# Moving the second chunk's inverse steps within the first chunk's pairs, and a copy from VectorE to ScalarE

## The diff under test

ACT copies the rest of the low scores behind its own part, for pairs 0 to 4, and DVE's calls for these pairs go. DVE's inverse steps of chunk 1 have four places per pair in place of five: the first is right behind the first right sides instead of behind `mask_ur`, and the one at the pair's end goes. In pair 1 three steps run, between the two masks, where eight ran at the pair's end; pairs 2 and 3 run 29 and 30 where they ran 28 each. What is left runs before pair 4, 4 steps where it was 2.

```diff
--- before.py
+++ after.py
@@ -983,6 +983,12 @@
             act.activation(low[block_of(0), :, :, :, :].rearrange("p s j q t -> p s (j q) t"),
                            score_pair[block_of(0), :, 0:4 * LOW].rearrange("p s (k t) -> p s k t", k=4), ACT.Copy)\
                 .then_inc(low_saved, 1)
+            if p <= PPC:
+                for b in range(1, NB - 1):
+                    ins = act.activation(low[block_of(b), :, :, :, BLK * b:LOW].rearrange("p s j q t -> p s (j q) t"),
+                                         score_pair[block_of(b), :, 0:4 * LOW]
+                                         .rearrange("p s (k t) -> p s k t", k=4)[:, :, :, BLK * b:LOW], ACT.Copy)
+                ins.then_inc(low_rest_saved, 1)
 
         def save_natural(p, j):
             act.wait_ge(kbn_full[j], p + 1)
@@ -1243,14 +1249,13 @@
             mask_scores(0, 1)
             prepare(7)
             prepare(8)
-            save_low_rest(0)
             prepare(9)
             inverse_steps(0, INV_STEPS)
 
         def pair(p):
             i = prepared_in(p)
             finish = p > 0 and not drained(p - 1)
-            steps = {1: (0, 0, 0, 0, 8), 2: (6, 6, 6, 4, 6), 3: (6, 6, 6, 4, 6)}.get(p, (0, 0, 0, 0, 0))
+            steps = {1: (0, 0, 0, 3), 2: (10, 7, 7, 5), 3: (9, 8, 8, 5)}.get(p, (0, 0, 0, 0))
 
             def some(k):
                 inverse_steps(1, steps[k])
@@ -1263,6 +1268,7 @@
                 save_right_side(p, 1, 0)
             else:
                 sides(0)
+            some(0)
             for k in i[:1]:
                 scan(k, 0)
                 scan(k, 1)
@@ -1270,7 +1276,6 @@
                     invert_decay(k)
             if finish:
                 mask_ur(p - 1)
-            some(0)
             sides(1)
             if p < 2:
                 prepare(i[1])
@@ -1299,9 +1304,8 @@
             update_state(p)
             if p > 1 and i:
                 invert_half(i[1], 1)
-            if p + 1 < NP:
+            if PPC < p + 1 < NP:
                 save_low_rest(p + 1)
-            some(4)
 
         def make_gap(c, f):
             dve.wait_ge(th_ready, c * NF1 + f + 1)
```

## What the kernel has to compute

```python
for t in range(S):
    kt, vt, rt = (k[:, :, t], v[:, :, t], r[:, :, t])
    wt, at, bt = (w[:, :, t], a[:, :, t], b[:, :, t])
    y[:, :, t] = np.einsum('bhd,bhde->bhe', rt, state)
    Sa = np.einsum('bhde,bhe->bhd', state, at)
    state_decay = state * wt[:, :, None, :] - np.einsum('bhd,bhe->bhde', Sa, bt)
    state = state_decay + np.einsum('bhd,bhe->bhde', vt, kt)
...
h = x @ w_in
g = h - np.tanh(h)
return (g @ w_out).astype(np.float32)
...
for e in range(E):
    h = np.maximum(x @ w1[e], 0.0)
    out += p[:, e:e + 1] * (h @ w2[e])
```

## Baseline

| what | value |
|---|---|
| median of 3 runs | 1584.03 us (1583.99 to 1585.2) |
| profiled execution: its time, its span | 1583.9 us, 1582.2 us |
| busy, share of the span: PE, DVE, ACT, GpSimd (POOL) | 93%, 52%, 25%, 23% |
| granted TensorE clock, mean of the core | 0.976 |
| chain that ended last: PE, DVE, issue, DMA | 82%, 12%, 2%, 2% |

### Its profile

The page is one execution under the profiler, slowest core; times in us unless marked ns, Lnnn a source line. Parts: engine busy times, 40 slices in busy tenths (PEclk is TensorE's granted clock), DMA queues, the critical chain, the costliest instruction groups (busy, mean ns, idle before and its releaser), DMA issues.

```text
span 1582.2 us, 37807 instructions
## 1 busy us (share of the span) xinstructions
PE 1464.7 (93%) x15888; PEld 1279.0 (81%) x15888; DVE 828.8 (52%) x1458; ACT 398.8 (25%) x814; POOL 367.9 (23%) x313
## 2 busy tenths in 40 slices
PE   3388789999999999999969999999999999999998
PEld 2266678878878977977858889999999999999997
DVE  8879668777777876944113333333333333333333
ACT  1022334333333333333323221111111111111111
POOL 6111545333333332312334302020020202020000
PEclk9977799999999999999989999999999999999999
DMA  8254683164065064030030311001010101000011
GB/s 199 72 141 126 184 209 93 52 172 125 17 179 153 1 160 119 1 89 20 1 108 1 101 57 35 1 0 36 0 37 0 36 0 36 0 0 0 0 50 50
DMA packets 85707, 105.29 MB, mean 67 GB/s; under 512 B 13330, under 2 KB 65554, under 8 KB 85578
## 3 DMA queue, kind: packets, MB, share of 16 engines
q1 hardware_dynamic: 84226, 102.75, 24.2%
q10 hardware_dynamic: 1352, 0.66, 0.2%
HBM read 74.24 MB, written 29.13 MB: 65 GB/s over the span
## 4 chain that ended last, share of the span: by engine, by line
PE 82%; DVE 12%; issue 2%; DMA 2%; ACT 1%; POOL 1%; SPq 1%; POOLq 0%; DVEq 0%; ACTq 0%
PE banks L1605 22%; PE banks L1615 21%; PE banks L895 10%; PE banks L904 9%; PE banks L659 3%; DVE tmp L1156 2%; DVE ld L1153 2%; PE banks L777 2%; PE banks L739 2%; DVE nvmak L1213 2%; PE banks L722 2%; PE banks L752 1%; PE banks L731 1%; PE banks L781 1%; PE banks L632 1%
## 5 line engine op out<-in xcount | busy, mean ns | idle before, releaser
L1605 PE MATMUL banks<-x2t,u 128*128 (+1 forms) x1536 | 376.7, 392 | 0.0
L1615 PE MATMUL banks<-u,hid 128*128 128x320 f32 x2304 | 362.5, 309 | 0.0
L1615 PEld LDWEIGHTS banks<-u,hid 128*128 128x128 f32 x2304 | 349.8, 188 | 13.0 <-issue 0.9
L1709 DVE SCALAR_TENSOR_TENSOR hid<-banks,hid 128x512 fp32r<-128x512 f32 x192 | 132.8, 692 | 404.4 <-ACT hid L1695 404.4
L1605 PEld LDWEIGHTS banks<-x2t,u 128*128 128x128 f32 x1536 | 282.4, 188 | 52.7
L1695 ACT ACTIVATE hid<-banks 128x512 fp32r<-128x512 f32 x192 | 114.9, 598 | 564.8 <-PE banks L1605 564.8
L895 PE MATMUL banks<-xt,wi 128*128 128x512 f32 x768 | 195.4, 398 | 14.2 <-POOL xt L1392 13.2
L904 PE MATMUL banks<-wo,hid 128*128 128x320 f32 x1152 | 183.5, 310 | 2.0 <-POOL hid L1397 1.6
L904 PEld LDWEIGHTS banks<-wo,hid 128*128 128x128 f32 x1152 | 174.5, 188 | 10.8 <-POOL hid L1397 3.9
L895 PEld LDWEIGHTS banks<-xt,wi 128*128 128x128 f32 x768 | 141.1, 190 | 42.8 <-POOL xt L1392 13.4
L1397 POOL TENSOR_TENSOR hid<-shared,hid 128x512 fp32r<-128x512 f32 x96 | 124.5, 1297 | 210.6 <-ACT hid L1068 210.6
(11 more groups left out here) (128 smaller groups left out, 1523.6 us busy)
## 6 DMA issues: line engine op xcount, KB each, us to landing
scaled_operands<-made SPq DMA_DIRECT2D x76, 192.4 KB, 3.7
kb<-scaled_operands SPq DMA_DIRECT2D x44, 192.0 KB, 3.7
made<-kbaw SPq DMA_DIRECT2D x38, 192.0 KB
made<-kbaw SPq DMA_DIRECT2D x41, 144.0 KB
raw<-w SPq DMA_DIRECT2D x8, 640.0 KB, 5.9
lam<-scaled_operands SPq DMA_DIRECT2D x44, 96.8 KB, 2.8
at<-scaled_operands SPq DMA_DIRECT2D x44, 96.0 KB, 2.9
raw<-w SPq DMA_DIRECT2D x8, 512.0 KB, 4.3
```

The source lines that it names most:

```text
L1605: mm = pe.matmul(self.p_up[f][:], self.u1[:, par, w, f * 128:(f + 1) * 128], self.xt[:, bass.ds(n, 1), x, :].rearrange("p o t -> p (o t)") ...
L1615: mm = pe.matmul(self.p_dn[t][:, 0:D], self.hid[:, f, h, t * 128:(t + 1) * 128], self.u2[:, par, w, f, :], start=(f == 0 and i == 0), stop ...
L1709: dve.scalar_tensor_tensor(out=ex.hid[:, f, 1, :], in0=ex.p_up[f][:], scalar=0.0, in1=ex.hid[:, f, 0, :].bitcast(F32), op0=ALU.max, op1=AL ...
```

## On the chip

The edit hardly moved the run time (-0.25%).

The changed kernel takes 1578.81 us, the median of 20 runs (1572.35 to 1585.8), beside 1584.09 us of the kernel before (20 runs, 1579.83 to 1588.3). The ratio is 0.9975, 95% interval 0.9965 to 0.9984: faster by 0.25%, about 4 us. The profiled execution took 1579.84 us and spans 1578.1 us, where the one before spanned 1582.2 us. Single runs of one kernel spread over 8.5 us before and 13 us here, so an effect of 1 us shows only in the order of events in the traces, not in the times.

A forecast was written before the change was run, and what follows sets the result against it. The prediction took DVE and a relay of PE, ACT and DVE as sharing the limit. Its terms, 1.2 + 0.5 + 3.4 + 2.6 - 2 = 5.7 us at pair 4, taken as 4.8 us, gave 1579.2 us, range 1575.0 to 1583.4.

The forecast's parts named there:

- The forecast of 4.8 us in all: Whole execution: 4.8 us saved, since most of the 5.7 us gained by pair 4 is kept to the end.
- 1.15 us from the copy ahead of the first inverse: DVE's low-score copy at 32.55 us, lasting 1.12 us, delays the first inverse, for which everything waits; removing it saves 1.15 us.
- 0.5 us for the copy before pair 1: Removing DVE's low-score copy before pair 1, which gates PE only for a moment, saves about 0.5 us, an estimate.
- 3.4 us for the other three copies: DVE's three remaining low-score copies stand in the part that DVE fills; removing them saves 3.4 us.
- 2 us "given back": Without steps at the pair's end DVE waits for PE's right sides; 2 us lost.
- The terms 1.4, 1 and -1.9 us: DVE idle: 1.4 us at the starts of pairs 2 and 3, 1 us more behind, less 1.9 us filled up.
- 2.6 us for the steps begun sooner: Transpose and two clears (3.3 us) move ahead of the mask at 105.19 us, which slips about 0.7 us; 2.6 us net.
- ACT's longer copies delay the turned answers: ACT's copies, 0.80 us before, take about 1 us more and delay the turned answers, but DVE is later; no cost counted.
- 5.7 us at pair 4, most is kept: 5.7 us gained at pair 4; pairs 4 to 7 hang on weight loads whose issue follows the same pairs, keeping most.

## Afterwards

### Why the prediction was right in its total and off in its parts

**The measured outcome and its main cause.** The kernel became faster by 0.25% (ratio 0.9975, 0.9965 to 0.9984). The main cause is that DVE, at the end of pair 1, no longer does eight inverse steps and a copy ahead of the right sides of pair 2. In the first trace of before PE had them ready at 108.4 us, and DVE took them at 113.23 us, behind these steps. The time from the start of the second mask to these right sides fell from 8.04 us (both traces of before) to 3.13 us in an undisturbed trace of the changed kernel, and to 4.89 us in the first one, at half of PE's clock. A smaller part comes earlier: with the copies on ACT, pair 1 starts at 82.82 to 83.91 us in four traces, and with the copies on DVE at 85.68 to 86.03 us in four others.

The times of whole executions support this. With the new places of the steps alone, and all copies back on DVE, the kernel had the whole gain: 1575.28 us, 0.9952 (0.9939 to 0.9965), beside 1582.79 us of before. With only the ends of pairs 2 and 3 freed and the eight steps still at the end of pair 1, it had none that is sure: 1581.83 us, 0.9994 (0.9983 to 1.0005), beside 1583.24 us of before. With the copies alone moved and the eight steps left in place it took 1578.42 us, 0.9966 (0.9953 to 0.998). So the steps gain through the end of pair 1, and the copies gain alone as well; both together, 1577.52 us in the same runs, gave no more than either. A different granted clock is not the reason: six runs of the changed kernel had 0.978 on average and the twelve of before beside them 0.977, at 1577.52 and 1582.79 us.

**What the 4.9 us consist of.** These 4.9 us are 8.04 less 3.13 us. The kernels differ in what they leave in the stretch between the second mask of pair 1 and the right sides of pair 2:

| kernel | what stands at the end of pair 1 | second mask to right sides |
|---|---|---|
| before, twice | DVE's copy, 8 steps | 8.04 us |
| copies on ACT | 8 steps | 6.49 us |
| copies on ACT, new table, first 3 steps at the end | 3 steps | 5.21 us |
| changed, second trace | nothing | 3.13 us |
| new steps, copies on DVE | DVE's copy | 3.40 us |

So the copy is worth 1.55 us (its 1.15 us and most of 0.46 us of waiting for its data) while the steps follow it, and 0.27 us once they are gone: PE needs over 3 us for the low scores, the turned answers and the right sides, and the copy fits into that. The five short steps put off are worth 1.28 us, the three long ones begun sooner 2.08 us. These are lengths in single traces, and the clock differed between them.

**The forecast of 4.8 us in all was right, in part by luck.** Measured were 4.0 us by the ratio, and 5.3 us between the medians. A gain before pair 1 that was forecast too small stood against copies at the ends of pairs 2 and 3 that brought nothing, and how much of a lead at pair 4 reached the end differed by 4 us between two executions of the changed kernel (below).

**1.15 us from the copy ahead of the first inverse: right.** The first right sides came at 63.03 us, where they had come at 64.07 us; 62.4 to 63.1 us in the other traces with the copy on ACT, 63.8 to 64.3 us in the others with it on DVE.

**0.5 us for the copy before pair 1, which "gates PE only for a moment": mis-sized.** From the first right sides of pair 0 to those of pair 1 it took 20.0 to 20.9 us in the four traces with the copies on ACT, and 21.5 to 22.2 us in the four with them on DVE. The means are 1.4 us apart.

**3.4 us for the other three copies, "in the part that DVE fills": the step that was wrong.** Only the copy at the end of pair 1 paid: 1.55 us while the steps stood behind it, 0.27 us once they were gone. For the other two, here are pairs 2 and 3 together, from pair 2's to pair 4's first right sides:

| kernel | DVE busy | DVE idle | length |
|---|---|---|---|
| before, two traces | 47.2 and 47.2 us | 3.8 and 3.9 us | 51.0 and 51.2 us |
| new steps, copies on DVE | 46.2 us | 3.8 us | 50.0 us |
| only the ends of pairs 2 and 3 freed | 44.7 us | 3.6 us | 48.3 us |
| copies on ACT, old steps | 45.6 us | 5.5 us | 51.1 us |
| copies on ACT, new table, first 3 steps at the end | 44.9 us | 5.8 us | 50.7 us |
| changed, two traces | 45.0 and 44.9 us | 5.9 and 5.8 us | 50.9 and 50.8 us |

The stretch view of DVE alone (busy, clock, DMA share, GB/s), for pair 2 and then pair 3: first the kernel before, then new steps with the copies on DVE, then the second trace of the changed kernel.

```profile
113.23:136.21 22.98, 20.38 (x45) 0.80 0.55 146
136.21:164.26 28.05, 26.86 (x54) 0.68 0.48 134
```

```profile
106.54:126.21 19.67, 17.11 (x45) 0.87 0.64 173
126.21:156.52 30.31, 29.09 (x58) 0.64 0.51 136
```

```profile
105.07:125.93 20.86, 16.12 (x43) 0.80 0.62 164
125.93:155.83 29.90, 28.82 (x56) 0.67 0.49 136
```

In the changed kernel DVE works 2.3 us less than before in these two pairs and stands idle 2.0 us more. Pair 3 is as full as the forecast read it (about 1 us idle in all eight traces), but pair 2 is not, and there the copies' time came back as waiting.

**2 us "given back" as DVE's idle time, because no steps stand at the pair's end: right in size, wrong in cause.** (The terms 1.4, 1 and -1.9 us give about 2 only with 1.4 us for each of the two pairs.) The idle time grew from 3.8 to 5.8 us, but only in the kernels with the copies on ACT, old steps included. With the copies on DVE and the pairs' ends freed it stayed at 3.8 and 3.6 us.

**2.6 us for the steps begun sooner: mechanism right, 1.7 us in the trace, not seen in the times.** With these three steps at the pair's end the right sides came 5.21 instead of 3.13 us after the second mask started; the second mask started 4.23 instead of 4.60 us after the first. That is 2.08 - 0.37 = 1.7 us. Yet that kernel took 1576.8 us (6 runs, at most 1578.23) and the changed one 1577.52 us in the same runs: the 1.7 us did not reach the end. In the profiled execution without the early beginning the first mask also came 1.4 us sooner (95.92 and 97.34 us), for which the edit gives no reason, and so pair 2 started only 0.3 us later. Where the 1.7 us went in the times was not isolated.

**What the sum left out.** It had no term for the five short steps that left the end of pair 1 (1.28 us there). They cost nothing behind it: pairs 2 and 3 together kept their length (50.9 and 50.8 us), although five more steps run behind pair 2's start; with the copies still on DVE they took 50.0 us.

**ACT's longer copies delay the turned answers, "but DVE is later than that": this failed once the steps had moved.** ACT's rest took 0.97 us, as forecast (about 1 us). The Trainium skill, "ScalarE: Activation LUTs", section "What ACT_TABLE_LOAD costs", states 186 ns + 0.833 ns per element for an instruction with immediate scale and bias; this case agrees within 0.03 us, with 0.80 us for 768 elements, 0.59 us for 512 and 0.37 us for 256. PE's work on the turned answers waits for ACT, 0.42 us in the kernel before (second trace, first fence) and 1.56 us in the changed kernel (second trace, second fence):

```profile
107.18 1.16 PE L752 MATMUL banks<-rt,shared 40*128 40x128 f32 x16 [0.42 <-ACT shared L978]
```

```profile
106.71 1.38 PE L752 MATMUL banks<-rt,shared 40*128 40x128 f32 x16 [1.56 <-ACT shared L978]
```

With the copies alone moved DVE was indeed later: PE waited another 0.94 us for DVE's right sides. In the changed kernel the right sides were there first (105.07 us), and PE's first answers of pair 2, which stand behind this work, started at 108.02 us. With the steps alone moved, these times are 106.54 and 107.86 us. With the steps alone moved pair 2 lasted 19.7 us, and 20.8 to 21.0 us in three traces with the same steps inside it and the copies on ACT. This is about 1.2 us given back. It fits the times: in runs on one chip the steps alone came out 2.2 us below both changes together (1575.28 and 1577.52 us; resampling the two sets of six runs gives 0.5 to 3.4 us). How much of that is ACT's copies is open, since the runs of the steps alone were also granted more clock (0.981 and 0.978 on average).

**"5.7 us at pair 4, most is kept": true on average, for no single trace.** At the first right sides of pair 4 the first trace of the changed kernel was ahead by 2.2 us (161.28 us) and the second by 7.7 us (155.83 us), against the mean of the two traces of before (164.26 and 162.75 us). At the end the two executions spanned 1578.1 and 1576.5 us. So 4 of the 5.5 us between them at pair 4 went away again, nearly all of it by pair 7, whose first right sides came at 222.4 and 220.6 us. Nothing changes later: from the first matmul of the experts to the last, all eight traces take 701.8 us. What takes a lead can be a transfer: with the copies alone moved, and with only the ends of pairs 2 and 3 freed, the profiled executions lost 6.6 and 6.4 us in pair 7 to raw operands that came late, and were the slowest of their kernels (1585.32 and 1587.24 us). Why these transfers are late in some executions was not tried.

### What to carry to other kernels

When an engine is nearly full in a stretch, look at where in the relay its work stands, not only at how much there is: work in front of a hand-over whose input is ready costs its whole length, while the same work where the engine waits for the others costs almost nothing. Work moved to another engine stands ahead of that engine's own hand-over, and has to be counted there too: here the copies put ACT's turned answers on the path. Two remedies that empty the same spot don't add up, so each is measured alone: here either half gave the whole gain, and the steps alone were the fastest of the kernels measured. A trace with an unexplained stall is taken a second time before its ladder of leads is believed.

### What the runs showed of the hardware

- **TensorE's granted clock differs from one execution of a kernel to the next.** From 96 to 99 us PE was busy all the time in both traces of the kernel before, and was granted 0.50 (1.2 GHz) in the first and 1.00 (2.4 GHz) in the second, behind 12 us of nearly the same work (10.26 and 10.34 us busy). The stretch view of PE alone, first and second trace:

```profile
96.00:99.00 3.00, 3.00 (x27) 0.50 0.49 109
```

```profile
96.00:99.00 3.00, 3.00 (x114) 1.00 0.44 117
```

From 102 to 120 us it was 0.50 in the first trace of the changed kernel and 0.81 in the second. In the first of these PE had stood for 1.8 us at "issue" before its clock fell; what caused that stop is open. Among the 20 runs of the changed kernel the one with the highest mean clock (0.984) took 1572.35 us, and the four with the lowest (0.971 to 0.973) took 1580.88 to 1585.8 us; its six later runs (0.975 to 0.981) show no such order. The Trainium skill, "TensorE: Matmul & The Clock Gate", section "What's actually happening", says that activity releases the throttle and that the window in which it is watched runs free of the kernel; the traces agree, in that PE's clock differs at the same place in two executions of one kernel.
- **A short inverse step on DVE (TENSOR_TENSOR) that starts while a GpSimd instruction runs ends only after that instruction.** In the changed kernel's first trace the step at 132.77 us lasts 0.42 us, and those that start within GpSimd's instructions of 133.07 and 135.45 us last 1.40 and 1.71 us. Between 60 and 170 us no short step of that trace that met none of GpSimd's instructions took more than 0.43 us. The timelines of DVE and then of GpSimd:

```profile
132.77 0.42 DVE L1159 TENSOR_TENSOR ld<-ld,tmp 128x256 f32<-128x256 f32 x1
133.23 1.40 DVE L1162 TENSOR_TENSOR tmp<-shared,ld 128x255 f32<-128x255 f32 x1
134.66 0.85 DVE L1159 TENSOR_TENSOR ld<-ld,tmp 128x255 f32<-128x255 f32 x1
135.55 1.71 DVE L1162 TENSOR_TENSOR tmp<-shared,ld 128x252 f32<-128x252 f32 x1
```

```profile
133.07 1.28 POOL L1376 TENSOR_TENSOR wi<-spare,wi 128x512 fp32r<-128x512 f32 x1 [2.51 <-ACT wi L1004]
134.50 0.72 POOL L1380 TENSOR_TENSOR wi<-spare,wi 64x256 fp32r<-64x256 f32 x1 [0.16 <-issue]
135.45 1.53 POOL L1384 TENSOR_TENSOR wo<-spare,wo 128x640 fp32r<-128x640 f32 x1 [0.22 <-issue]
```

The three steps that start so end 0.28 to 0.29 us after GpSimd's instruction does, however long it still had to run, so they were held for it and not merely slowed. The Trainium skill, "SBUF — State Buffer", section "SBUF: two separate sides", says that the port pair which these two engines share is locked for a whole instruction, where a DVE instruction has two SBUF inputs and the one of GpSimd reads SBUF; these rows agree with it.
